# Attention, soft MoE and switch MoE in one kernel: block sums in a score bank, carried by ScalarE; contiguous left operands; early weights behind the attention loads; scatters without a wait between them

**Profiler page.** One profiled execution on the slowest core, in us unless ns is written; L12 is line 12 of the kernel. 1 busy time (PEld: TensorE's weight loads), 2 busy tenths in 40 slices (PEclk: granted clock), 3 DMA queues, 4 the chain that ended last, 5 costly groups with the idle time before them and its releaser, 6 DMA issues.

```text
span 367.3 us, 8979 instructions
## 1 busy us (share of the span) xinstructions
PE 324.2 (88%) x3264; PEld 233.9 (64%) x3265; DVE 175.8 (48%) x406; ACT 143.3 (39%) x329; POOL 100.8 (27%) x181
## 2 busy tenths in 40 slices
PE   1879979989988999999977599999999999999991
PEld 0566657666766773433427158888888888888880
DVE  2577768777786552550214678323232223313231
ACT  1466667676787432131110073322223131313231
POOL 5566656666676000000000000122121211112121
PEclk9999999999999999899996999999999999999997
DMA  7999999999999907989950930021111101010110
GB/s 306 356 424 411 421 424 425 419 422 418 419 419 408 396 7 261 416 343 435 369 237 0 344 117 1 30 78 46 47 42 43 57 29 57 29 57 29 57 60 31
DMA packets 15147, 81.64 MB, mean 222 GB/s; under 512 B 2312, under 2 KB 2312, under 8 KB 10512
## 3 DMA queue, kind: packets, MB, share of 16 engines
q1 hardware_dynamic: 11936, 73.08, 49.1%
q0 software_dynamic: 1920, 6.29, 4.5%
q10 hardware_dynamic: 1264, 1.92, 1.6%
HBM read 74.99 MB, written 6.29 MB: 221 GB/s over the span
## 4 chain that ended last, share of the span: by engine, by line
PE 60%; DMA 19%; DVE 6%; ACT 5%; POOL 4%; issue 3%; SPq 2%; DVEq 0%; ACTq 0%; POOLq 0%
PE ps L918 34%; DMA ring<-in_vt 11%; DMA ring<-in_moe_w 8%; PE ps L638 3%; POOL ring L511 3%; PE ps L651 3%; PE ps L904 3%; PE ps L608 3%; ACT work L985 2%; PE ps L756 2%; DVE ps L1171 2%; PE ps L805 2%; PE ps L659 2%; PE ps L717 1%; PE ps L936 1%
## 5 line engine op out<-in xcount | busy, mean ns | idle before, releaser
L918 PE MATMUL ps<-high_w2b,hid_high 128*128 (+1 forms) x184 | 71.7, 390 | 0.0
L918 PE MATMUL ps<-low_w2b,hid_high 128*128 (+1 forms) x184 | 71.7, 390 | 0.0
L918 PE MATMUL ps<-high_w2b,hid_low 128*128 (+1 forms) x184 | 71.6, 389 | 0.0
L985 ACT ACTIVATE work<-ps,small 128x120 f32<-128x120 f32 x192 | 53.9, 368 | 38.9 <-DVE small L1175 38.6
L564 POOL DMA_INDIRECT out_x<-work,small x24 | 23.6, 982 | 143.4 <-DVE small L1408 88.2
L1415 DVE SCALAR_TENSOR_TENSOR hid_low<-ps,hid_high 128x1024 fp32r<-128x1024 f32 x26 | 31.8, 1224 | 56.6 <-ACT hid_high L1086 56.5
L1068 ACT ACTIVATE work<-ps,small 128x512 f32<-128x512 f32 x24 | 16.5, 690 | 94.0 <-PE ps L918 87.3
L608 PE MATMUL ps<-ident,work 128*120 128x128 f32 x192 | 32.2, 292 | 10.8 <-ACT work L985 10.6
L918 PEld LDWEIGHTS ps<-high_w2b,hid_low 128*128 128x128 f32 x184 | 34.5, 188 | 7.3
L918 PEld LDWEIGHTS ps<-high_w2b,hid_high 128*128 128x128 f32 x184 | 34.6, 188 | 6.9
L918 PEld LDWEIGHTS ps<-low_w2b,hid_high 128*128 128x128 f32 x184 | 34.6, 188 | 6.7
(11 more groups left out here) (230 smaller groups left out, 366.3 us busy)
## 6 DMA issues: line engine op xcount, KB each, us to landing
ring<-in_moe_w SPq DMA_DIRECT2D x12, 2048.0 KB, 11.9
ring<-in_qk SPq DMA_DIRECT2D x16, 1104.0 KB, 14.2
ring<-in_v SPq DMA_DIRECT2D x16, 780.0 KB, 10.2
ring<-in_moe_w SPq DMA_DIRECT2D x10, 512.0 KB, 17.9
x_or_g<-in_moe_w SPq DMA_DIRECT2D x2, 2048.0 KB, 10.1
ring<-in_vt SPq DMA_DIRECT2D x7, 384.0 KB, 8.9
comb<-in_vt SPq DMA_DIRECT2D x7, 384.0 KB, 8.5
whole_w2b<-in_moe_w SPq DMA_DIRECT2D x4, 512.0 KB, 9.1
```

The source lines that it names most:

```text
L918: last = pe.matmul(ps[:, 4 + u, :], hidden_part[:, u, m * P:(m + 1) * P], matrix[:, bass.ds(e * UNIT + m * DM, DM)], start=m == 0 and i == ...
L985: last = act.activation(probs[u][:, j, :], sc[u][:, j // 2, (j % 2) * KC:(j % 2 + 1) * KC], ACT.Exp, bias=negmax[u][:, j:j + 1], scale=flo ...
```

**Starting point.**

- median of 3 runs: 369.28 us (368.68 to 370.42)
- the profiled execution: 368.98 us, its span 367.3 us
- granted TensorE clock, mean: 0.98
- busy: TensorE, VectorE, ScalarE, GpSimd: 324.2, 175.8, 143.3, 100.8 us
- the chain that ended last, by engine: TensorE 60%, DMA 19%, VectorE 6%, ScalarE 5%, GpSimd 4%
- loads of a head pair: 1104 KB queries and keys, 780 KB values, 384 KB transposed values
- one weight unit: 2048 KB

**Reference program.**

```python
# attention: 4 batches, 8 heads, 768 positions, head size 64
k_sum = k.reshape(B, H, nb, 32, D).max(axis=3)      # 24 block keys
v_sum = v.reshape(B, H, nb, 32, D).mean(axis=3)     # 24 block values
scores_l = where(|i - j| < 16, scale * q @ k.T, -1e9)
scores_s = scale * q @ k_sum.T + log(32)
a = softmax(concat([scores_l, scores_s]))
x = (a @ concat([v, v_sum])) -> rows of 512, 3072 of them
# soft MoE per batch: 8 experts, 4 slots each, D 512, F 1024
logits = x @ phi;  d = softmax over rows;  slot_input = d.T @ x
h = relu(slot_input[e] @ w1[e]);  slot_out[e] = h @ w2[e]
x = softmax over slots(logits) @ slot_out
# switch MoE: cosine logits / tau, best of 8 experts, gate = its probability
out[rows of e] = gate * (relu(x @ w1b[e]) @ w2b[e])
```

**Change tried.** Seven edits. (1) The product that makes a pair's block sums moves from the first value step of the pair before to the first scores of the pair itself, and writes an unused part of a score bank. (2) ScalarE carries the sums to SBUF instead of VectorE, behind the transposed probabilities of the step before; the first pair stays with VectorE. (3) GpSimd halves the next pair's values before it fills in a pair's sums, but fills the first pair's sums first of all. (4) ScalarE signals each of a step's four exponentials, and each transpose waits for its own. (5) All four early weight units are loaded behind the last attention load. (6) ScalarE writes `si_sb` and `h_sb` with their columns regrouped, so that TensorE's left operands are contiguous. (7) GpSimd issues the scatters without waiting for the one before to end; those who reuse a buffer wait for its scatter, and SyncE waits for all of them at the end.

```diff
-    EARLY_BEHIND = ((1, 1), (2, 1), (3, 3), (3, 3))
+    EARLY_BEHIND = ((3, 3),) * 4
-        block_sums = [av[u][3 * SLAB:4 * SLAB, BANK - P:BANK] for u in range(2)]
+        first_sums = av[0][3 * SLAB:4 * SLAB, BANK - P:BANK]
+        block_sums = [flat[3 * SLAB:4 * SLAB, 2 * u * BANK + BANK // 2:2 * u * BANK + BANK // 2 + P] for u in range(2)]
...
@@ sync, at its end
+            for u in range(2):
+                sp.wait_ge(rows_out[u], n_items * 16)
+                sp.sem_inc(all_written, 1)
@@ gpsimd
             fill_gaps(0)
+            fill_sums(0)
             halve(1)
-            fill_sums(0)
             for n in range(1, B * NPAIR):
                 fill_gaps(n)
-                fill_sums(n)
                 if n + 1 < B * NPAIR:
                     halve(n + 1)
+                fill_sums(n)
...
                 pool.indirect_dma_start(out, bass.IndirectOffsetOnAxis(id_buf[u], 0), o_sb[u], None,
                                         bounds_check=NTOK - 1, oob_is_err=False).then_inc(rows_out[u], 16)
-                pool.wait_ge(rows_out[u], n * 16 + 16)
-                pool.sem_inc(rows_left, 1)
@@ tensor
             def scores(b, s):
                 if g == 0:
                     pe.wait_ge(gaps_filled, b * NPAIR + pair + 1)
                     pe.sem_inc(pair_started, 1)
+                    if not (isinstance(b, int) and b * NPAIR + pair == 0):
+                        pe.wait_ge(vb_ready, b * NPAIR + pair)
+                        sums_by_block(block_sums[u], pair)
+                elif g == 2 and not (isinstance(b, int) and b * NPAIR + pair == 0):
+                    pe.wait_ge(vsum_ready, b * NPAIR + pair)
+                    pe.sem_inc(bank_left, 1)
...
             def probs_T(b, s):
-                pe.wait_ge(exp_done, b * NSTEP + s + 1)
                 for j in range(4):
+                    pe.wait_ge(exp_done, (b * NSTEP + s) * 4 + j + 1)
                     last = pe.transpose(pt[s % 2][0:KC, j, :], probs[s % 2][:, j, :], ident[:, :])
...
             def weighted_values(b, s):
-                if g == 0:
-                    ahead_pair(sums_by_block, b, pair + 1, u)
...
-                last = pe.matmul(ps[:, 1, c * SLOTS:(c + 1) * SLOTS], every_fourth(si_sb, c), selr,
+                last = pe.matmul(ps[:, 1, c * SLOTS:(c + 1) * SLOTS], si_sb[:, c * P:(c + 1) * P], selr,
...
-                    last = pe.transpose(ps[:, 2 + pr % 2, m * P:(m + 1) * P], every_fourth(h_sb[pr % 2], m),
+                    last = pe.transpose(ps[:, 2 + pr % 2, m * P:(m + 1) * P], h_sb[pr % 2][:, m * P:(m + 1) * P],
@@ scalar
+            def carry_sums(b, s):
+                if s % NG == 0:
+                    n = b * NPAIR + s // NG
+                    act.wait_ge(vsum_done, n + 1)
+                    act.wait_ge(sums_filled, n)
+                    act.activation(vsum[3 * SLAB:4 * SLAB, 1:1 + P], block_sums[s % 2], ACT.Copy).then_inc(vsum_ready, 1)
             def batch(b, last_batch):
                 for s in range(NSTEP):
                     ahead(exps, b, s + 1, NSTEP, last_batch)
                     act.wait_ge(pT_done, b * NSTEP + s + 1)
                     act.activation(probsT[s % 2][0:KC, :, :], pt[s % 2][0:KC, :, :], ACT.Copy).then_inc(pT_ready, 1)
+                    ahead(carry_sums, b, s + 1, NSTEP, last_batch)
...
-                act.activation(si_sb[:, half], ps[:, 0, half], ACT.Copy).then_inc(si_ready, 1)
+                half = slice(u * DC // 2, (u + 1) * DC // 2)
+                act.activation(column_groups(si_sb)[:, half, :], by_fours(ps[:, 0, :])[:, half, :], ACT.Copy)\
+                   .then_inc(si_ready, 1)
...
-                act.wait_ge(rows_left, n * 2 + u + 1)
+                if not (isinstance(n, int) and n == 0):
+                    act.wait_ge(rows_out[u], n * 16)
@@ vector
             def attended(b, s):
                 dve.wait_ge(av_done, b * NSTEP + s + 1)
-                if g == 0:
-                    ahead_pair(copy_block_sums, b, pair + 1, u)
```

More of the change, by code:

```diff
@@ L223, in attention_soft_moe_switch_moe @@
         vT_loaded = [sem(f"vT_loaded{u}") for u in range(2)]; vb_ready = sem("vb_ready"); first_vb = sem("first_vb")
-        vsum_done = sem("vsum_done"); vsum_ready = sem("vsum_ready"); sums_filled = sem("sums_filled")
+        vsum_done = sem("vsum_done"); vsum_ready = sem("vsum_ready"); first_vsum = sem("first_vsum"); bank_left = sem("bank_left"); sums_filled = sem("sums_filled")
         kmax_ready = sem("kmax_ready"); gaps_filled = sem("gaps_filled"); pair_started = sem("pair_started"); top_seq = sem("top_seq")
@@ L256, in attention_soft_moe_switch_moe @@
         y_tile_done = sem("y_tile_done"); o_ready = [sem(f"o_ready{u}") for u in range(2)]; id_ready = sem("id_ready")
-        scatter_issued = sem("scatter_issued"); rows_left = sem("rows_left"); rows_out = [sem(f"rows_out{u}") for u in range(2)]
+        scatter_issued = sem("scatter_issued"); all_written = sem("all_written"); rows_out = [sem(f"rows_out{u}") for u in range(2)]
         def unit_of(kidx):
@@ L281, in load_unit, with by_fours, column_groups @@
                           t[e].rearrange("(f p c) n -> p f (c n)", f=halves, p=P)).then_inc(unit_loaded[kidx], 16)
-        def every_fourth(rows, c):
-            return rows.rearrange("p (q c) -> p c q", c=DC)[:, c, :]
+        def by_fours(rows):
+            return rows.rearrange("p (q c) -> p c q", c=DC)
+        def column_groups(rows):
+            return rows.rearrange("p (c q) -> p c q", c=DC)
         def load_last(eng, half, u):
@@ L448, in _ @@
                             load_matrix(w2b, r, unit_of(r), w2b_loaded)
+            sp.wait_ge(list_ready, 1)
+            n_items = sp.value_load(items_i[0:1, 3 * LIST + E + 1:3 * LIST + E + 2], min_val=NPT, max_val=NIT)
+            for u in range(2):
+                sp.wait_ge(rows_out[u], n_items * 16)
+                sp.sem_inc(all_written, 1)
         @block.gpsimd
@@ L459, in link @@
                 pool.wait_ge(pool_seq, seq[0])
-            pool.sem_inc(rows_left, 2)
             pool.memset(mask[:, :, :], 0.0)
@@ L487, in fill_sums @@
                 b, pair = n // NPAIR, n % NPAIR
-                pool.wait_ge(vsum_ready, n + 1)
+                if n:
+                    pool.wait_ge(vsum_ready, n)
+                else:
+                    pool.wait_ge(first_vsum, 1)
                 pool.wait_ge(v_loaded[pair], b * 16 + 16)
@@ L580, in _, with sums_by_block @@
             pe.wait_ge(consts_ready, 1)
+            def sums_by_block(to, pair):
+                pe.matmul(to, vb[pair % 2], ident[:, :], start=True, stop=True, tile_position=(0, 3 * SLAB),
+                          skip_group_check=True).then_inc(vsum_done, 1)
             def scores(b, s):
@@ L673, in _ @@
             scores(0, 0)
-            sums_by_block(0, 0, 0)
+            pe.wait_ge(first_vb, 1)
+            sums_by_block(first_sums, 0)
             scores(0, 1)
@@ L731, in _ @@
             for c in range(DC):
-                if c == 0:
-                    pe.wait_ge(si_ready, 2)
-                last = pe.matmul(ps[:, 1, c * SLOTS:(c + 1) * SLOTS], every_fourth(si_sb, c), selr,
+                if c % 2 == 0:
+                    pe.wait_ge(si_ready, c // 2 + 1)
+                last = pe.matmul(ps[:, 1, c * SLOTS:(c + 1) * SLOTS], si_sb[:, c * P:(c + 1) * P], selr,
                                  start=True, stop=True)
@@ L984, in exps @@
                 for j in range(4):
-                    last = act.activation(probs[u][:, j, :], sc[u][:, j // 2, (j % 2) * KC:(j % 2 + 1) * KC], ACT.Exp,
-                                          bias=negmax[u][:, j:j + 1], scale=float(D) ** -0.5)
-                last.then_inc(exp_done, 1)
+                    act.activation(probs[u][:, j, :], sc[u][:, j // 2, (j % 2) * KC:(j % 2 + 1) * KC], ACT.Exp,
+                                   bias=negmax[u][:, j:j + 1], scale=float(D) ** -0.5).then_inc(exp_done, 1)
+            def carry_sums(b, s):
[4 more added lines that the diff above has]
+                    act.activation(vsum[3 * SLAB:4 * SLAB, 1:1 + P], block_sums[s % 2], ACT.Copy).then_inc(vsum_ready, 1)
             def batch(b, last_batch):
@@ L1019, in _ @@
             for u in range(2):
-                half = slice(u * DM // 2, (u + 1) * DM // 2)
-                act.activation(si_sb[:, half], ps[:, 0, half], ACT.Copy).then_inc(si_ready, 1)
+                half = slice(u * DC // 2, (u + 1) * DC // 2)
+                act.activation(column_groups(si_sb)[:, half, :], by_fours(ps[:, 0, :])[:, half, :], ACT.Copy)\
+                   .then_inc(si_ready, 1)
             act.wait_ge(cexp_in, 1)
@@ L1028, in _ @@
                     act.wait_ge(hT_done, pr - 1)
-                act.activation(h_sb[pr % 2], ps[:, pr % 2, :], ACT.Relu, scale=rowmask[:, pr:pr + 1])\
+                act.activation(column_groups(h_sb[pr % 2]), by_fours(ps[:, pr % 2, :]), ACT.Relu,
+                               scale=rowmask[:, pr:pr + 1])\
```

(10 more changed lines are left out.)

**After the run.** New time over old: 0.9891, so faster.

The changed kernel takes 364.68 us (median of 4 runs, 363.39 to 365.38) against 368.99 us before (median of 4): a ratio of 0.9891, with a 95% interval of 0.9847 to 0.9936, which makes 4.0 us less (the two medians lie 4.3 us apart). It is faster, by less than was forecast, and 0.2 us above the range.

What follows compares the result with a forecast made beforehand. The prediction took the attention to decide, held by its load queue and TensorE's waits for ScalarE. From 369.3 us it took off 4, 5 and 0.8 us to reach 359.5 us, with a range of 355.5 to 364.5.

Steps and rivals of the forecast that it cites:

- The early weights behind the last pair give back 0.32 us a pair, about 4 us.: Attention loads: with two weight units gone from among them, pairs drop from 6.75 to 6.43 us, about 4 us in all.
- ScalarE, which idles before its exponentials, takes the copy over.: Attention: VectorE's 0.30 us copy of the sums leaves each pair's chain; with the earlier transposes 0.35 us a pair, 5 us.
- Transposes behind each exponential take part of TensorE's wait, 0.35 us a pair with the copy.: Attention: they use TensorE's 0.62 us waits for ScalarE; with the copy at most 0.6, taken 0.35 us, 14 pairs 5 us.
- the sums are now carried only one step before their use: Attention, strongest slower way: GpSimd's 1.5 us fill behind a load-bound halving delays TensorE over 1 us a pair; slower, chance 0.05.
- The moved units do no harm: After the attention: DMA engines rest at 7 GB/s in the slice from 128 us, so what follows shifts with its end.
- The contiguous operands give 0.8 us.: Eight slot-input products: they fall from 2.0 towards the 1.2 us of the same shape with a contiguous operand, 0.8 us.
- The freed scatters give nothing: Item stage: TensorE is busy throughout, so scatters issued without waiting bring no gain.

**Why the prediction was right in its direction and wrong in its size.**

The forecast was 359.5 us, 9.8 us less; measured were 4.0 us less. The main cause of the outcome is that the attention, which was to give nine of these microseconds, gave none: its end stood at 123.64 us before and at 123.75 us after. Moving the early weights behind the attention's loads ended it 2.0 us sooner, and the edits to the attention's own work gave just that back: at the second pair TensorE stood idle for 2.6 us, waiting for block sums that GpSimd filled in behind a halving, and that pair was done 3.8 us later than with the weights moved alone (32.49 against 28.65 us); the looped pairs behind it won back about half. What came are about 2 us between the attention and the items, where the sum had 0.8 us and the trace of the kernel before has a stretch of half clock that the other trace has not, and 1.5 to 1.7 us at the end of the program, where the sum had nothing. So the right direction owes something to luck. Step by step:

- "The early weights behind the last pair give back 0.32 us a pair, about 4 us." The mechanism holds and the size was off: with that edit alone the attention ended 2.0 us earlier and the kernel took 0.9940 of the time before (0.9899 to 0.9980). The prediction took the 6.43 us of the late pairs as a pair free of the load queue. They were the pairs of the last batch, which stands outside the loop; with the weights moved, the looped pairs took 6.63 us, and the load queue had cost whole waits of 1.5 and 0.5 us at two places.
- "ScalarE, which idles before its exponentials, takes the copy over." This step failed. ScalarE idles before two of a pair's three groups of exponentials, 0.6 to 0.8 us, and the copy stands before the third, where it had gone from one piece of work to the next already. Such a copy takes 0.30 us there, and a second one behind it lengthened the pair by 0.17 us, from 6.41 to 6.58, all of the 0.16 us that it adds. The copy moved from VectorE's part of the chain to ScalarE's. A looped pair still got shorter with one signal for all four exponentials, 6.46 us against 6.63 with the weights moved alone; how much of these 0.17 us is VectorE's copy and how much the new place of the block-sum product was not taken apart.
- "Transposes behind each exponential take part of TensorE's wait, 0.35 us a pair with the copy." This failed too. ScalarE copies the transposed probabilities of a step behind the next step's exponentials, so the values stay behind all four of them, whenever the transposes run. With one signal for all four again, a looped pair took 6.46 us instead of 6.41, pauses of 0.46, 0.28 and 0.16 us inside groups of value products shrank to one of 0.17 us, and the attention ended at the same time.
- The term that the sum put at nothing was the wait for the block sums. The prediction named it, "the sums are now carried only one step before their use", but only as its way to about 374 us. In the steady pairs GpSimd is in time. At the second pair it is not: its fill stood behind a halving that waited until 19.87 us for its load, TensorE was idle for 2.6 us, and behind that its granted clock was half until about 30.5 us. Against the kernel with the early weights alone the second pair was done 3.8 us later and the fourth 4.0 us later. From there to the end of the third batch the looped pairs, 6.41 us instead of 6.63, won back 1.8 us (97.14 against 94.97 us there), and the last batch, with pauses of 0.28 and 0.16 us, nothing more: the attention ended 2.1 us later (123.75 against 121.62 us), which is what the moved weights had given. Taking the second pair's sums first removed its wait and the low clock, but put 2.55 us of waiting one step later, and with longer pauses in the last batch the attention ended only 0.4 us sooner.
- "The moved units do no harm" held: the kernel with them alone had its last soft MoE weights 2.2 us earlier, at 188.64 us instead of 190.87.
- "The contiguous operands give 0.8 us." They give 1.2 us: the eight products fell from 2.04 to 0.86 us, their weight loads from 327 to 191 ns. Another 1.7 us in the two traces is the clock, which fell to half at about 151.3 us in the kernel before and not after. It is not the operands' doing as far as the runs show, since a kernel that kept them strided kept its clock too. Together the down products start 2.9 us earlier, of which 1.95 us arrive in the landing of the last weights. The next weight units are issued when the first expert products free their places, at 156.29 us before and 153.45 us after; before, the queue had nearly run dry by then (82, 147 and 246 GB/s in the three microseconds from 156 us), after, it went on at 320 to 410 GB/s. That no more than this pause could be won back is argued from these rows. Alone, the edit's time was 0.9969 of before (0.9935 to 1.0003), which does not tell it from nothing. The Trainium skill, page "SBUF — State Buffer", section "Door 1: The DMA port swizzle", says that SBUF has lines of 16 bytes, that at least two hits a line are needed for full bandwidth, and that each access that crosses into a new line pays. Every fourth fp32 value is one hit a line, and the weight loads of 327 ns against 191 ns agree.
- "The freed scatters give nothing" failed at the end. In the item stage it is true, 11.86 us an item before and after. But from the last scatter's start to the end of the span it took 6.2 us before and 4.5 us after, and 6.0 us when GpSimd alone was made to wait again, a kernel of 0.9943 of the time before (0.9897 to 0.9989) against 0.9891 (0.9847 to 0.9936). These intervals overlap; the stretch at the end was 4.5 to 4.9 us in all four traces without GpSimd's wait and 6.0 to 6.3 us in all four with it. The step looked only at where TensorE is busy, and the end of the program lies behind that. That it is GpSimd's branches out of its loops that take the 1.5 us is argued from this, not seen in a row.

Two things stay open. The pauses inside groups of value products appear in the first and the last batch only, where the program reaches code for the first time, and with three waits fewer a step one of 0.17 us was left; that TensorE runs out of instructions there was not shown. And no kernel took the copy of the sums off ScalarE's chain, or moved the block-sum product from ahead of the scores, so what either would give is not measured; nor is the old order for the second pair's sums together with one signal for the exponentials.

**What to carry to other kernels.**

Before a faster stretch is taken for the same work without a wait, check that it is the same code: the last batch, outside the loop, ran 0.2 us a pair faster than the looped ones, and its pace was no bound for them. An engine's idle time is worth something only at the place in its program order where it lies; here the moved copy stood where the engine had no pause. A buffer that is filled only one step before its use needs a look at the first pairs too, where the loads set the pace of the filling engine. And the end of a program is a stage of its own: here it was 1.5 us shorter when SyncE, which had nothing else to do, waited for the last transfers in GpSimd's place.

**What the runs showed of the hardware.**

- ScalarE reads PSUM at a stride of four fp32 values as fast as it reads it contiguously: 128x512 elements took 689 ns in both kernels, 128x256 took 383 ns in both. Regrouping in an eviction was free here.
- A small ScalarE copy (32x128) delays the next group of work by 0.30 us when it stands alone, and a second one right behind it adds 0.16 us.
- TensorE's granted clock fell to half in the first expert products of one kernel and stayed full in another with the same strided products ahead, one trace of each. Eighteen executions of the kernel before, measured side by side, took 366.19 to 370.49 us: the seven with a mean granted clock of 0.985 or more took 366.19 to 366.94 us, the eleven with 0.981 or less 367.18 to 370.49 us. A difference of 1.7 us between two traces is not yet the change's.
- GpSimd's wait for the last scatter cost 1.5 us at the end of the program, compared with leaving that wait to SyncE: 6.0 us against 4.5 from the last scatter's start.
